# Attention stage: another order of work on ScalarE and VectorE

**Trace summary.** How to read it: one execution, slowest core, us unless ns; L and a number is a source line. 1 busy time by engine, 2 the same in 40 slices (tenths; PEclk the granted TensorE clock), 3 DMA queues, 4 the chain that set the end, 5 groups by cost and what they waited for, 6 DMA issues and landing times. The chain is left out here.

```text
span 798.4 us, 14883 instructions
## 1 busy us (share of the span) xinstructions
PE 705.9 (88%) x3953; PEld 540.2 (68%) x3954; DVE 428.5 (54%) x1026; ACT 331.9 (42%) x694; POOL 189.5 (24%) x268
## 2 busy tenths in 40 slices
PE   5888988988789999999999814999999999899980
PEld 2555555555568888888888613887888888788870
DVE  3677777777276766676666456626613411561122
ACT  3666765666022323232323226635624422662223
POOL 3445545445322222222221100001000100100001
PEclk9999999999999999999999956899999999999996
DMA  3333233231410000000000047753831710284000
GB/s 90 89 120 111 69 116 116 70 110 60 161 66 14 14 26 13 26 13 26 13 26 14 32 159 272 268 182 139 290 115 40 249 53 26 102 300 147 16 28 7
DMA packets 33312, 75.69 MB, mean 95 GB/s; under 512 B 4656, under 2 KB 4656, under 8 KB 33264
## 3 DMA queue, kind: packets, MB, share of 16 engines
q1 hardware_dynamic: 29168, 64.33, 24.5%
q0 software_dynamic: 3520, 9.74, 3.2%
q10 hardware_dynamic: 576, 1.06, 0.4%
HBM read 63.26 MB, written 13.69 MB: 96 GB/s over the span
## 5 line engine op out<-in xcount | busy, mean ns | idle before, releaser
L175 POOL TENSOR_SCALAR att_prob<-att_prob,att_row_inv 128x128 f32<-128x128 f32 (+2 forms) x144 | 84.3, 605 | 98.0 <-DVE att_row_inv L332 98.0
L1189 POOL DMA_INDIRECT out<-moe_y,moe_token x25 | 29.4, 1177 | 299.1 <-ACT moe_y L1218 299.1
L1350 PE MATMUL moe_h_ps<-moe_w_hi,moe_x_hi 128*128 x176 | 74.8, 425 | 13.9 <-DVE moe_w_lo L1284 11.0
L466 PE MATMUL att_t_ps<-ident,att_prob 128*128 128x128 f32 (+1 forms) x400 | 61.5, 289 | 21.3 <-ACT att_pt L251 17.5
L1274 DVE TENSOR_TENSOR moe_ht_lo<-moe_ht_ps,moe_ht_hi 128x1024 fp32r<-128x1024 f32 x25 | 30.6, 1223 | 92.0 <-ACT moe_ht_hi L1212 92.0
L1379 PE MATMUL moe_y_ps<-moe_w_hi,moe_ht_hi 128*128 x176 | 71.5, 406 | 2.4 <-DVE moe_ht_lo L1274 2.4
L1284 DVE TENSOR_TENSOR moe_w_lo<-w_raw,moe_w_hi 128x1024 f32 x56 | 64.8, 1219 | 16.2 <-ACT moe_w_hi L1228 15.3
L1350 PE MATMUL moe_h_ps<-moe_w_lo,moe_x_hi 128*128 x176 | 72.1, 410 | 0.0
L1350 PE MATMUL moe_h_ps<-moe_w_hi,moe_x_lo 128*128 x176 | 71.9, 408 | 0.0
L466 PEld LDWEIGHTS att_t_ps<-ident,att_prob 128*128 128x128 f32 (+1 forms) x400 | 43.3, 143 | 41.4 <-ACT att_pt L251 17.7
L1379 PE MATMUL moe_y_ps<-moe_w_hi,moe_ht_lo 128*128 x176 | 69.5, 395 | 0.0
(11 more groups left out here) (175 smaller groups left out, 1416.8 us busy)
## 6 DMA issues: line engine op xcount, KB each, us to landing
w_raw<-in_w SPq DMA_DIRECT2D x72, 512.0 KB, 5.6
moe_x_row<-routed SPq DMA_DIRECT2D x25, 258.0 KB, 3.0
att_v<-in_v SPq DMA_DIRECT2D x16, 320.0 KB, 2.9
att_q<-in_qT SPq DMA_DIRECT2D x32, 144.0 KB, 2.8
att_k<-in_kT SPq DMA_DIRECT2D x32, 144.0 KB, 2.8
att_w_raw<-in_w_out SPq DMA_DIRECT2D x8, 256.0 KB, 3.0
att_w_raw<-in_w_in SPq DMA_DIRECT2D x8, 256.0 KB, 3.0
routed<-ffn_padding ACTq DMA_DIRECT2D x4, 258.0 KB, 3.8
```

The costliest lines, as they stand in the source:

```text
L175: done = g.tensor_scalar(p, p, row_inv[:, c:c + 1], 1.0, ALU.mult, ALU.mult)
L466: done = t.transpose(out[0:p.shape[1], o:o + P], p, ident[:, :])
L1189: g.indirect_dma_start(out, bass.IndirectOffsetOnAxis(ap=token[:, k:k + 1], axis=0), y[:, k % 2], None, bounds_check=TOKENS - 1, oob_is_er ...
L1350: done = t.matmul(h_ps[:, n * 512:(n + 1) * 512], xs[:, b, k * P:(k + 1) * P], ws[:, bass.ds(par, 1), k, n * 512:(n + 1) * 512], start=(k ...
```

**Timings so far.**

| what | value |
|---|---|
| time, median of 3 runs (lowest to highest) | 800.85 us (798.72 to 802.1) |
| the profiled execution: its time, its span | 800.17 us, 798.4 us |
| attention's share of it, about | the first 195 us |
| one turn: from one pair's copy of B to the next pair's (L251, 150.35 and 162.23 us) | 11.88 us |
| 120 to 160 us, busy: TensorE, VectorE, ScalarE, GpSimd | 36.38, 29.62, 24.95, 21.65 of 40 us |
| 60 to 240 us, TensorE (L466) waiting for ScalarE's copy L251 | 15.0 us in 12 waits, longest 1.8 |
| 60 to 240 us, ScalarE's exponential (L227) waiting for the tail's maximum L324 | 27.4 us in 12 waits, longest 2.4 |
| mean granted TensorE clock | 0.96 of full speed |

**Computes.**

```python
# batch 4, heads 8, seq 576, head_dim 64
scores = scale * np.matmul(q, k.transpose(0, 1, 3, 2))
mask = (pos[:, None] // 64) >= (pos[None, :] // 64)
scores = np.where(mask, scores, -1000000000.0)
scores = scores - np.max(scores, axis=-1, keepdims=True)
attn = np.exp(scores)
attn = attn / (np.sum(attn, axis=-1, keepdims=True) + 1e-09)
return np.matmul(attn, v).astype(np.float32)
```

**Modification.** In a turn ScalarE used to make the weights' high half, copy A of the next pair, take the tail's exponential (`exps_d`), and copy B, the turned 384-wide tile. Now it copies A, makes the high half, copies B, and takes the tail's exponential last. VectorE used to invert the tail's sums before the next pair's first maximum, and to make the weights' low half between its copy of A and the tail's maximum. Now the maximum `max_a` comes before the tail's inversion, and the low half is the last work of the turn. TensorE's, GpSimd's and SyncE's lists stay as they are.

```diff
@@ ScalarE, turn(n, b, hi, c, scaled)
                 exps_b(n + 1)
                 keep(n, b, "D")
                 exps_c(n + 1)
+                keep(n + 1, 1 - b, "A")
                 high(n, b, hi, c, scaled)
-                keep(n + 1, 1 - b, "A")
+                keep(n + 1, 1 - b, "B")
                 exps_d(n + 1)
-                keep(n + 1, 1 - b, "B")
 
             exps_a(0)
             exps_b(0)
             exps_c(0)
             keep(0, 0, "A")
+            keep(0, 0, "B")
             exps_d(0)
-            keep(0, 0, "B")
@@ VectorE, turn(n, b, hi, lo, c, scaled, first)
+                max_a(n + 1)
                 invert_d(n)
-                max_a(n + 1)
                 keep(n, b, "C")
                 max_b(n + 1)
                 keep(n, b, "D")
...
                 invert_c(n + 1)
                 keep(n + 1, 1 - b, "A")
-                low(n, b, hi, lo, c, scaled)
                 max_d(n + 1)
                 keep(n + 1, 1 - b, "B")
+                low(n, b, hi, lo, c, scaled)
```

**Estimate beforehand.** The prediction took the turn to be bound by the ring through VectorE and ScalarE, near 11.2 us: 0.7 us less in some 14 turns, about 10 us, so 800.85 - 10 = 791 us, range 785.5 to 797.5 us.

**Effect.** Faster: a run takes 2.4% less time than it did.

The kernel after takes 783.07 us (779.88 to 783.43, four runs), the kernel before 801.36 us (798.72 to 802.1, four runs). The ratio is 0.976, with a 95% interval from 0.9734 to 0.9786: about 18.3 us faster. The forecast was 791 us.

What follows compares the result with a forecast made beforehand.

Steps and rivals of the forecast that it cites:

- this wait and its 1.2 us: Before turning C, TensorE waits 1.23 us for ScalarE's copy of B; turning C could start about 1.2 us earlier.
- that 0.5 us of the 1.2 would be lost again: In the attention turn, not all of TensorE's 1.2 us stays; the turn settles near 11.2 us, 0.7 us less.
- the ring through VectorE and ScalarE: In the attention turn, the loop of work through these two engines was to be the limit, near 11.2 us.
- The low half was priced at 0.95 us in its new place: On VectorE, the low half after the copy of B ends near 150.3; `max_a` starts there, only 0.5 us earlier.
- The later tail inversion was to cost 0.4 us before turning D: Behind the 1.02 us `max_a`, the inversion delays GpSimd's tail; TensorE loses some 0.4 us before turning D.
- A delay of the first maximum was passed on in full: A's exponentials and C's scores, maximum and exponentials follow `max_a`, with 0.4 to 0.8 us of gain.
- The forecast let the later stages pass the gain on: After attention, the later stages are not touched and should pass on the gain of about 10 us.
- The way to the other side: VectorE's list limits; the later inversion delays turning D about 0.5 us in 15 turns: 808 us; slower by over 0.5%: 0.07.

**Why the direction was right and the size was not.**

**The main cause.** Before the change TensorE stood still for 1.1 to 1.2 us in every turn of 11.88 us, before turning the tiles of group C, because the buffer was not free: ScalarE's copy of B stood behind the tail's exponential, which waited for the tail's maximum, which stood behind the 0.95 us low half on VectorE. Afterwards TensorE turns C as soon as the scores of A are done, with no wait, is busy in 59.94 of 60 us, and the turn takes 10.61 us. The 15 turns of the profiled execution got 18.6 us shorter, attention as a whole 21.0 us. ScalarE's new order alone closed this wait fully, and the kernel took 788.1 us against 802.68, 14.6 us less. That order also puts copy A ahead of the weights' high half, which no run tried by itself; from turning A to turning B TensorE takes 1.93 us both before (145.68 to 147.61) and after (143.26 to 145.19), so no gain shows there. The step of the forecast that named this wait and its 1.2 us was right.

**The step that failed: that 0.5 us of the 1.2 would be lost again.** The forecast had the turn settle near 11.2 us, 0.7 us less, "bound by the ring through VectorE and ScalarE". It settled at 10.61, and 1.27 us was gained: nothing of it was lost, and the turn was bound by TensorE's own list and not by that ring. Over the 14 turns that the forecast counted, the 0.59 us between 11.2 and 10.61 make 8.3 us, which is about the distance from 791 to 783. (That this fits so well is luck in part: what the later stages kept back, below, was mostly made up by 2.4 us won before the first and after the last copy of B.) Three parts of the step, each measured:

- *The low half was priced at 0.95 us in its new place.* It took 0.68 us there. The 0.95 us was measured beside GpSimd's multiplication of C, which itself took 1.79 us then and 1.36 us after. The first maximum, forecast for 0.65 us after the scores of A, started 0.11 us after them. The shorter low half is 0.27 us of this difference; VectorE's copy of B started 0.1 us earlier than forecast, and in the rows the low half and the maximum each start nearly 0.1 us ahead of the end of the instruction before them, where the forecast added whole durations.
- *The later tail inversion was to cost 0.4 us before turning D.* It came true in the first turn alone, where TensorE waited 0.42 us for the tail (turned at 22.59 us). In the settled turns GpSimd was 0.2 to 0.4 us ahead: it finished the tail at 138.99 us, and TensorE came to it at 139.27, after other products. With the inversion put back ahead of the maximum the turn was 10.52 us, so its later place cost 0.09 us a turn at most.
- *A delay of the first maximum was passed on in full.* It isn't. There is slack: with the low half back in its early place the maximum started 0.32 us after the scores in every second turn, with the inversion first again 0.39 to 0.45 us after, and in both TensorE's scores of C waited for nothing and the turn stayed at 10.56 and 10.52 us. Only at 0.90 us, with ScalarE's order alone, did the scores of C wait (0.34 us), and the turn was 10.99 us. So the slack ends between 0.45 us, which cost nothing, and, by an estimate, 0.56 us (0.90 less 0.34). By these, even a maximum at the forecast's 0.65 us would have cost TensorE 0.1 to 0.2 us and not 0.5.

**What VectorE's half of the change is worth.** The two engines' orders overlap. VectorE's alone saved 0.89 us of the turn (790.97 us in all), by bringing the same copy of B forward: TensorE's wait for it fell from 1.23 to 0.35 us. ScalarE's alone saved 0.89 as well. Together they saved 1.27 and not 1.78, because TensorE then has no wait left to remove. Behind ScalarE's order VectorE's still brings 0.38 us a turn, and the total falls from 788.1 to 783.07 us. And beside ScalarE's new order, either of VectorE's two moves is enough to start the first maximum within 0.45 us: taking back the one or the other left the kernel at 785.76 or 784.71 us, within the uncertainty of 783.07. My theory during the experiments, that either chain by itself holds most of the 11.88 us, fell: it asked for 797 us with ScalarE's order alone.

**The loss behind attention.** The forecast let the later stages pass the gain on. They kept back 3.8 us in the profiled execution, 3.0 of it in the dense layer and routing, where TensorE ran about 6 us at 1.2 GHz (granted clock 0.50) and before had been at 2.4 GHz, behind a stretch that was as idle (busy 0.74 of 2 us after, 0.75 before). Part of this varies from run to run: the four runs of one unchanged experiment kernel spread from 780.7 to 786.56 us, the quickest with the highest clock, and the quickest run of the kernel after, 779.88 us, had a clock of 0.964 beside 0.96 in the others. Whether the new timing also makes such a drop likelier was not tried.

**The way to the other side**, VectorE's list as the limit with the inversion holding up D (808 us), did not occur at all.

**VectorE and GpSimd slow each other.** The low half and GpSimd's multiplication of C took longer when they ran together: 0.95 and 1.79 us together, 0.68 and 1.36 us apart, and with the low half put back early the pair 0.95 and 1.79 us returned. The Trainium skill, "SBUF — State Buffer", section "Who interferes with whom", says that a VectorE instruction with two inputs in SBUF contends with a GpSimd instruction that reads SBUF. The trace agrees: the low half has two inputs in SBUF, and it took 0.95 us beside the multiplication and 0.68 us apart from it.

**What to carry to other kernels.**

When the limiting engine shows one large wait per iteration, walk back from it through each in-order list: what stands ahead of the releasing instruction without being needed by it can be moved behind it, and two engines' lists can each offer the same gain, which counts once. Before subtracting a loss because something else now comes later, measure its slack against the point where the limiting engine really needs it. A duration read while another engine slowed the instruction isn't its duration in another place.

**What was not expected of the hardware.**

A VectorE instruction on only 128x2 values (the inversion of C's sums, L330) took 0.66 to 0.73 us in 12 of the 16 pairs in the kernel after, where it started within 0.04 us of GpSimd's scaling of q, and 0.16 to 0.28 us in the runs where it started 0.08 to 0.22 us ahead of it. The late case, in the kernel after:

```profile
144.16 0.67 POOL L169 TENSOR_SCALAR att_q<-att_q 128x576 f32<-128x576 f32 x1
144.17 0.67 DVE L330 TENSOR_SCALAR att_row_inv<-att_row_sum 128x2 f32<-128x2 f32 x1
145.66 0.31 PEld L466 LDWEIGHTS att_t_ps<-ident,att_prob 128*128 128x128 f32 x3 [0.17 <-DVE att_pt L347]
```

The early case, in the kernel after with the inversion of the tail put back ahead of the first maximum:

```profile
137.18 0.17 DVE L330 TENSOR_SCALAR att_row_inv<-att_row_sum 128x2 f32<-128x2 f32 x1
137.29 0.67 POOL L169 TENSOR_SCALAR att_q<-att_q 128x576 f32<-128x576 f32 x1
```

In the late case VectorE's copy of A comes later, and the weight load for turning B waits 0.17 us for it; this may be why the turn is 0.09 us shorter with the inversion first, which no run isolated. The second thing was the clock: at the end of the dense layer it stayed at 0.50 for some 4 us, from 433 to 437, while TensorE was busy all the time, and in the kernel before, whose TensorE list is the same, it did not fall there, behind the same idle time. What sets it off stays open.
